# Bits of a hash made from a copy: ScalarE reads the bank, GpSimd compares

**Profiler page.** One profiled execution on the slowest core, in us unless ns is written; L12 is line 12 of the kernel. 1 busy time (PEld: TensorE's weight loads), 2 busy tenths in 40 slices (PEclk: granted clock), 3 DMA queues, 4 the chain that ended last, 5 costly groups with the idle time before them and its releaser, 6 DMA issues.

```text
span 789.4 us, 10771 instructions
## 1 busy us (share of the span) xinstructions
PE 760.3 (96%) x3744; PEld 648.6 (82%) x3744; DVE 359.6 (46%) x508; ACT 424.7 (54%) x779; POOL 417.9 (53%) x391
## 2 busy tenths in 40 slices
PE   3999999999999999999999999999999999999998
PEld 2898998998988777788888888888888888888886
DVE  3788888888877433333232432242222322222222
ACT  1677777777778444454444544454444544444443
POOL 4355586586675567745544445445444454454442
PEclk9999999999999999999999999999999999999999
DMA  5667668769764163333333333333333532443321
GB/s 155 166 147 192 151 152 200 167 148 202 171 154 120 53 164 95 94 93 104 85 105 95 93 106 93 95 93 94 107 97 90 160 94 93 106 141 101 95 79 53
DMA packets 50485, 94.86 MB, mean 120 GB/s; under 512 B 11136, under 2 KB 13184, under 8 KB 50432
## 3 DMA queue, kind: packets, MB, share of 16 engines
q1 hardware_dynamic: 50432, 94.18, 45.7%
HBM read 66.06 MB, written 3.24 MB: 88 GB/s over the span
## 4 chain that ended last, share of the span: by engine, by line
PE 68%; POOL 13%; issue 6%; DMA 5%; DVE 3%; SPq 3%; ACT 2%; POOLq 0%; ACTq 0%; DVEq 0%
PE ring L769 31%; PE ring L793 8%; PE trans L793 8%; PE trans L791 7%; PE ring L791 7%; DMA y_qk<-lo 5%; PE out_acc L752 3%; POOL lo L321 3%; PE trans L733 2%; POOL wi_lo L386 1%; POOL rest L366 1%; POOL wo_lo L391 1%; PE ring L721 1%; POOL hi L314 1%; POOL even L361 1%
## 5 line engine op out<-in xcount | busy, mean ns | idle before, releaser
L391 POOL TENSOR_TENSOR wo_lo<-w_raw,wo_hi 128x512 fp32r<-128x512 f32 x96 | 124.5, 1297 | 256.9 <-ACT wo_hi L523 256.9
L769 PE MATMUL ring<-x_hi,wi_hi 128*128 128x512 f32 x384 | 150.4, 392 | 2.6 <-POOL wi_lo L386 2.4
L769 PE MATMUL ring<-x_lo,wi_hi 128*128 128x512 f32 x384 | 149.5, 389 | 0.0
L769 PE MATMUL ring<-x_hi,wi_lo 128*128 128x512 f32 x384 | 149.4, 389 | 0.0
L530 ACT ACTIVATE act_raw<-ring 128x512 f32<-128x512 f32 x96 | 57.4, 598 | 139.7 <-PE ring L769 139.7
L386 POOL TENSOR_TENSOR wi_lo<-w_raw,wi_hi 128x512 fp32r<-128x512 f32 x96 | 127.3, 1326 | 4.5 <-ACT wi_hi L517 4.5
L487 ACT ACTIVATE probs<-ring,neg_max 128x768 f32<-128x768 f32 x96 | 86.7, 903 | 71.6 <-DVE neg_max L608 71.5
L608 DVE TENSOR_REDUCE neg_max<-ring 128x1 f32<-128x768 f32 x96 | 91.7, 955 | 44.1 <-PE ring L722 42.6
L658 DVE SCALAR_TENSOR_TENSOR act_raw<-act_raw,s_col 128x512 f32<-128x512 f32 x48 | 43.7, 910 | 139.9 <-ACT act_raw L530 139.9
L661 DVE SCALAR_TENSOR_TENSOR act_raw<-act_raw,ring 128x512 f32<-128x512 f32 x48 | 33.0, 688 | 156.3 <-ACT act_raw L530 156.3
L618 DVE TENSOR_TENSOR pt_lo<-trans,pt_hi 128x512 fp32r<-128x512 f32 x144 | 95.0, 680 | 3.7 <-ACT pt_hi L495 3.7
(11 more groups left out here) (83 smaller groups left out, 1320.3 us busy)
## 6 DMA issues: line engine op xcount, KB each, us to landing
w_raw<-in_w_in SPq DMA_DIRECT2D x96, 256.0 KB, 2.8
w_raw<-in_w_out SPq DMA_DIRECT2D x96, 256.0 KB, 2.6
raw<-in_qk SPq DMA_DIRECT2D x16, 384.0 KB, 3.4
x_qk<-hi SPq DMA_DIRECT2D x32, 192.0 KB, 4.2
y_qk<-hi SPq DMA_DIRECT2D x32, 192.0 KB, 4.7
y_qk<-lo SPq DMA_DIRECT2D x32, 192.0 KB, 4.9
inv_rows<-inv_dram SPq DMA_DIRECT2D x16, 384.0 KB, 4.8
v_raw<-in_v SPq DMA_DIRECT2D x16, 192.0 KB, 3.8
```

The lines of the kernel that those rows point to most:

```text
L391: g.tensor_tensor(wo_lo[u % 2][:], w_raw[:, (2 * u + 1) % RW], words(wo_hi[u % 2][:]), ALU.subtract).then_inc(wo_lo_done, 1)
L769: m = mm(hid[u % 2], a[u % 2][:, w], c[:, x], start=n == 0, stop=n == 3 * KT - 1)
```

**Starting point.**

- median of three runs: 792.04 us (791.16 to 792.33)
- the profiled execution: 791.15 us, its span 789.4 us
- TensorE busy: 760.3 us (96%)
- VectorE busy: 359.6 us (46%)
- ScalarE busy: 424.7 us (54%)
- GpSimd busy: 417.9 us (53%)
- granted TensorE clock: 1.0

**Reference program.**

```python
q_bits = (np.einsum('bhsd,dk->bhsk', q, proj) > 0)      # 16 heads, 768 tokens, 64 wide, 6 bits
k_bits = (np.einsum('bhsd,dk->bhsk', k, proj) > 0)
mask = q_bucket[:, :, :, None] == k_bucket[:, :, None, :]
scores = np.where(mask, scale * (q @ k.T), -1e9)
attn = softmax(scores)
x = (attn @ v)                                          # 1536 x 512
x = (s * relu(x @ w_in1) ** 2 + b) @ w_out1
h = x @ w_in2
out = (h * clip(h + 3, 0, 6) / 6) @ w_out2
```

**Patch.** VectorE's two comparisons per head are gone. ScalarE copies each half of the hash products into act_raw, a buffer that is free in the attention stage, and GpSimd makes the bits of both halves from the copies, in head h at t = 1 for head h + 1. TensorE waits for the copy, not for the bits, before it writes the bank again. GpSimd's subtraction for the low part of a pair of heads (x_low) moves from t = 5 of the even head to t = 1 of the next, odd one.

```diff
@@ -120,6 +120,8 @@
         threshold = sb("threshold", [ZR, 1])
         weight = sb("weight", [ZR, 1])
 
+
+        z = [act_raw[c][0:ZR, 0:HALF] for c in range(2)]
         s_col, b_col = sb("s_col", [P, 1]), sb("b_col", [P, 1])
 
         result = probs_all[:, 0:KT * DM].rearrange("p (m n) -> p m n", m=KT)
@@ -134,7 +136,7 @@
         proj_loaded, sb_loaded = sem("proj_loaded"), sem("sb_loaded")
         consts_done, cols_done, proj_step = sem("consts_done"), sem("cols_done"), sem("proj_step")
         scaled, hi_done, lo_done = sem("scaled"), sem("hi_done"), sem("lo_done")
-        z_ready, bits_done = sem("z_ready"), sem("bits_done")
+        z_ready, z_read, bits_done = sem("z_ready"), sem("z_read"), sem("bits_done")
         parts_placed, bits_placed = sems(2, "parts_placed"), sems(2, "bits_placed")
         scores_ready, max_done, exp_done = sem("scores_ready"), sem("max_done"), sem("exp_done")
         alike_done, flags_done = sem("alike_done"), sem("flags_done")
@@ -212,7 +214,7 @@
 
             def place_bits(h):
                 x, placed, rows = x_qk[h % 2], bits_placed[h % 2], slice(HD, XR)
-                sp.wait_ge(bits_done, 2 * h + 2)
+                sp.wait_ge(bits_done, h + 1)
                 sp.dma_start(words(x[rows, 0]), words(bits[0:2 * BITS])).then_inc(placed, 16)
                 sp.dma_start(words(x[rows, 1]), words(bits[KROW:ZR])).then_inc(placed, 16)
 
@@ -320,6 +322,15 @@
                     pool.wait_ge(z_ready, 2 * h)
                 g.tensor_tensor(lo[:], raw[h % 2][:], words(hi[:]), ALU.subtract).then_inc(lo_done, 1)
 
+            def hash_bits(h):
+                pool.wait_ge(z_read, 2 * h + 2)
+                if h:
+                    pool.wait_ge(bits_placed[(h - 1) % 2], ((h - 1) // 2 + 1) * 32)
+                for c in range(2):
+                    m = g.tensor_scalar(bits[:, c * HALF:(c + 1) * HALF], z[c], threshold[:], weight[:],
+                                        ALU.is_gt, ALU.mult)
+                m.then_inc(bits_done, 1)
+
             def values_high(h):
                 pool.wait_ge(v_loaded[h % 2], h // 2 * 16 + 16)
                 if h >= 2:
@@ -412,6 +423,7 @@
             scale_queries(0)
             split_high(0)
             split_low(0)
+            hash_bits(0)
             g.memset(words(pt_hi[:, :, P:BW]), 1.0).then_inc(ones_done, 1)
             g.memset(words(pt_lo[:, :, P:BW]), 0.0).then_inc(ones_done, 1)
             scale_queries(1)
@@ -425,8 +437,14 @@
                     scale_queries(h + 2)
                 if t == 0 and h % 2 == 0 and h >= 4:
                     normalise(pair)
+                if i == 4:
+                    hash_bits(1)
+                if t == 1 and h and h + 1 < NH:
+                    hash_bits(h + 1)
                 if t == 1 and h % 2 == 0 and h >= 4:
                     mean_of_values(pair)
+                if t == 1 and h % 2 and h >= 5:
+                    x_low((h - 5) // 2)
                 if t == 1 and h:
                     flags(h - 1)
                     inverses(h - 1)
@@ -438,8 +456,6 @@
                 if t == 5:
                     values_high(h)
                     values_low(h)
-                if t == 5 and h % 2 == 0 and h >= 4:
-                    x_low(pair)
                 if t == 5 and h % 2 and h >= 3:
                     add_rest((h - 3) // 2)
                 if i == NU - 6:
@@ -479,6 +495,12 @@
         def _(act):
             sc = nc.scalar
 
+            def hash_read(h, c):
+                act.wait_ge(z_ready, 2 * h + c + 1)
+                if h:
+                    act.wait_ge(bits_done, h)
+                sc.activation(z[c], out_acc[0:ZR, 0:HALF], ACT.Copy).then_inc(z_read, 1)
+
             def exponential(u):
                 at = slice(u, u + 1)
                 act.wait_ge(max_done, u + 1)
@@ -554,6 +576,8 @@
                             act.wait_ge(stored, blk * KT * 16)
                         sc.activation(result[:, m], acc[m][:], ACT.Copy).then_inc(copied_act, 1)
 
+            hash_read(0, 0)
+            hash_read(0, 1)
             for i in range(NU + LAG):
                 h, t = divmod(i, QT)
                 if t == 3 and h:
@@ -565,6 +589,12 @@
                 if i >= LAG:
                     for n in groups_of(i - LAG):
                         turned_high(n)
+                if i in (2, 3):
+                    hash_read(1, i - 2)
+                if t == 5 and h + 2 < NH:
+                    hash_read(h + 2, 0)
+                if t == 0 and h and h + 1 < NH:
+                    hash_read(h + 1, 1)
                 if t == 5 and h % 2 == 0 and 4 <= h:
                     x_high((h - 4) // 2)
                 if i == NU - 7:
@@ -596,13 +626,6 @@
         def _(dve):
             vec = nc.vector
 
-            def hash_bits(h, c):
-                dve.wait_ge(z_ready, 2 * h + c + 1)
-                if h:
-                    dve.wait_ge(bits_placed[(h - 1) % 2], ((h - 1) // 2 + 1) * 32)
-                vec.tensor_scalar(bits[:, c * HALF:(c + 1) * HALF], out_acc[0:ZR, 0:HALF], threshold[:], weight[:],
-                                  ALU.is_gt, ALU.mult).then_inc(bits_done, 1)
-
             def row_max(u):
                 dve.wait_ge(scores_ready, u + 1)
                 vec.tensor_reduce(neg_max[:, u:u + 1], scores_at(u), AX.XY, ALU.max, negate=True
@@ -631,21 +654,13 @@
                 vec.scalar_tensor_tensor(proj_w[rows, 1, cols], proj_raw[rows], sign, words(proj_w[rows, 0, cols]),
                                          ALU.mult, ALU.subtract).then_inc(proj_step, 1)
             dve.wait_ge(consts_done, 9)
-            hash_bits(0, 0)
-            hash_bits(0, 1)
             for i in range(NU + LAG + 1):
                 h, t = divmod(i, QT)
-                if i in (3, 4):
-                    hash_bits(1, i - 3)
-                if t == 0 and h and h + 1 < NH:
-                    hash_bits(h + 1, 0)
                 if i < NU:
                     row_max(i)
                 if i > LAG:
                     for n in groups_of(i - LAG - 1):
                         turned_low(n)
-                        if t == 0 and h + 1 < NH and n == groups_of(i - LAG - 1)[0]:
-                            hash_bits(h + 1, 1)
                 if t == 2 and h:
                     reciprocals(h - 1)
 
@@ -700,7 +715,7 @@
             def hash_products(h, c):
                 pe.wait_ge(lo_done, h + 1)
                 if h or c:
-                    pe.wait_ge(bits_done, 2 * h + c)
+                    pe.wait_ge(z_read, 2 * h + c)
                 if c == 0 and h >= 3:
                     pe.wait_ge(c1_read, h - 2)
                 cols = slice(c * HALF, (c + 1) * HALF)
@@ -741,7 +756,7 @@
                     pe.wait_ge(v_lo_done, h + 1)
                     if c == 0:
                         pe.wait_ge(ones_done, 2)
-                        pe.wait_ge(bits_done, 2 * min(h + 3, NH))
+                        pe.wait_ge(z_read, 2 * min(h + 3, NH))
                         if h:
                             pe.wait_ge(c1_read, h)
                     else:
```

**Estimate beforehand.** The prediction took TensorE to bound the attention stage, busy 28.96 us in a steady 30. Minus 4 us of its waits and plus 0.9 at the start left minus 3: 789.0 us, range 785.5 to 793.0.

**Effect.** Slower: a run takes 2.4% more time than it did.

The kernel with the change takes 810.92 us (median of four runs, 810.25 to 811.76), beside 792.18 us for the kernel before: 1.0237 of it, 95% interval 1.0219 to 1.0254, so slower by about 18.7 us. The prediction was 789.0 us with a range up to 793.0. The profiled execution took 811.76 us, its span 810.0 us. That span is 20.6 us longer than the one of the kernel before, so what is read from these two traces adds up to 20.6 us and not to the 18.7 us between the medians.

What follows compares the result with a forecast made beforehand.

Steps and rivals of the forecast that it cites:

- GpSimd's two operations at 1.1 us a head: Attention stage: making the bits on GpSimd was estimated at 1.1 us a head, from a 128x768 operation taking 0.91 us.
- GpSimd has room: Attention stage: GpSimd, busy 21.83 us in a steady 30 us, was said to have room for two more operations per head.
- The way to the other side: Attention heads: denominators late behind the second copy, reciprocals stalling row maxima, 0.5 us in fourteen heads: 799 us; slower 0.12.
- The gain that was forecast: Steady attention heads: about half of 8 us of TensorE's waits for banks over some fourteen heads would go, minus 4 us.
- the copies' effect on ScalarE's exponentials: ScalarE in the attention stage: the copies push exponentials and high parts back by up to 0.5 us each.
- The start was put at 0.9 us: Start of the attention stage: head 0's bits come later by two copies and two GpSimd operations replacing VectorE's two, plus 0.9.
- room on GpSimd above all in the 17.8 us: GpSimd's queue in the attention stage: a pair's low part no longer waits 17.8 us in order for ScalarE, giving room.

**Why the prediction was wrong.**

- **The main cause: GpSimd's comparison was priced at a third of its time.** The prediction put GpSimd's two operations at 1.1 us a head, from a plain two-factor product of 128x768 in 0.91 us. They take 3.3 us a head, 1.65 us each. With the same two operations multiplying in place of comparing, each took 0.655 us and the kernel 799.8 us in place of 810.9, 8.6 us above the kernel before beside it: some 10 of the 18.7 us lost. With the bits made by VectorE from ScalarE's copies the kernel took 798.1 us. The error was to read a time per element from one operation and give it to another: 0.91 us for 768 columns says nothing of a comparison. The Trainium skill, in GPSIMD Engine Reference, section 8 Key points, holds VectorE to be about twice as fast on elementwise work. By that alone two operations of 0.668 us on VectorE would be an estimated 2.7 us a head on GpSimd, nearer than 1.1; the trace shows still more, 1.65 us for 0.668.

- **"GpSimd has room" was judged by a share of busy time.** It was busy 21.8 us of 30, and 3.3 us per head of some 15 us brought it to 26 to 27.6. The room was not where the new work was put. In the profile after, GpSimd runs all but unbroken from 168.5 to 190.1 us on the chain that ended last, through the comparisons to the denominators, and VectorE waits for those at each reciprocal, 18.0 us over eleven heads.

- **The way to the other side was named and priced too low.** The prediction said that GpSimd would make the denominators late and VectorE's reciprocals would stall ahead of the row maxima, at 0.5 us a head, and gave slower a chance of 0.12. The stall came, 1.6 us a head (18.0 / 11). It is not the whole price: with the denominators made ahead of the comparisons the stall was gone, and the kernel still took 806.8 us, with GpSimd busy 26 to 26.9 us of 30 by the same work in another order.

- **The gain that was forecast did not come, and the copies cost more than it.** The prediction found 6.2 us of TensorE's waits for the transposes' banks in 165 us and expected half of it to go. With the bits made by VectorE from the copies, 0.3 us were left of it. But TensorE then waited 7.8 us for something new: the second half of the hash products needs the bank that ScalarE copies out, and that copy stood behind an exponential and two high parts. The prediction counted the copies' effect on ScalarE's exponentials and not who waits for the copies. With VectorE's comparisons kept and the copies moved ahead of the high parts, that new wait was gone, but 3.4 us of the transposes' wait were back, and the fifteen heads from first to last reciprocal took 219.2 us in place of 223.0, beside 220.1 in the kernel before. That is 0.9 us and not 8 or 4, read from one trace each; a kernel of the same speed as the one before (the low part moved alone) read 219.8. To take the comparisons from VectorE brought nothing that shows: with GpSimd multiplying in their place the fifteen heads took 223.2 us, as against 223.0. What it would bring with the copies early as well, no run shows.

- **The start was put at 0.9 us and cost 10.4.** The sum counted head 0's bits alone (its own terms, 1.0 + 1.1 - 1.3, give 0.8). It left out that GpSimd waits in order for the copies before it can split head 1, and that head 1's bits stand behind head 2's split, which waits 6.7 us for transfers. With the first two heads' bits on VectorE the kernel took 805.4 us in place of 810.9, and the first reciprocal came 6.2 us earlier. About 4 us of the start remain there. The trace with all bits on VectorE shows most of them: head 1's bits end at 30.40 us and not at 26.65. The second copy starts 1.2 us after its products, behind an exponential and two high parts, and takes 0.48 us; and the two comparisons that follow take 2.35 us, where the kernel before had one of 0.67 left to make. No run took these apart. With the whole change TensorE stood idle 5.64 us for head 1's bits, its granted clock fell to 0.50, and 1.8 of the 10.4 us came behind that; the prediction had no term for it.

- **The moved low part did no harm, and gave no room that counted.** The prediction found room on GpSimd above all in the 17.8 us that the low part no longer waits for ScalarE. Moved alone it gave 792.18 us beside 792.27, so that wait had not set the time; and with the whole change GpSimd waited 14.9 us for ScalarE's copies in its place.

The parts do not add exactly: each was removed from another mixture. What stays open is the split of the last 3.6 us, which were left with VectorE comparing and the copies early (795.9 beside 792.27), between the copies in the start, the clock there and VectorE's slow comparisons told of below.

**What to carry to other kernels.**

Before an operation moves to another engine, look for a row of that engine with the same operation, not only the same shape; where there is none, the price is a range, here 0.66 us (a product) to 1.65 us (a comparison), and the forecast has to hold at its upper end. Then follow the moved work in the new engine's queue: what stands behind it, and who waits for that. Splitting one step into a copy and a comparison also makes two waits of one, and the bank is now held until an engine with other duties ahead in its queue has come round to it.

**What the runs showed of the hardware that was not expected.**

A comparison on GpSimd costs 1.0 us more than a product on the same 44x384 tile with the same per-row operands (1.654 against 0.655 us). A trace of it was in the profile before: on 128x6 tiles GpSimd's two comparisons took 264 and 254 ns, a sum of the same shape 201.

With VectorE making the bits from ScalarE's copies, its comparison took 0.467 us on average from 90 to 255 us, less than the 0.668 us straight from the bank. With the copies moved ahead of ScalarE's high parts as well, the same operation averaged 0.717 us:

```profile
L629 DVE TENSOR_SCALAR bits<-act_raw,threshold,weight 44x384 fp32r<-44x384 f32 x20 | 13.6, 717 | 0.2
```

In the start of that second kernel two of them took 2.73 us, from 13.15 to 15.88 us:

```profile
13.15 2.73 DVE L629 TENSOR_SCALAR bits<-act_raw,threshold,weight 44x384 fp32r<-44x384 f32 x2 [3.97 <-ACT act_raw L497]
```

while GpSimd worked on two tiles of its own, to 15.66 us:

```profile
12.95 0.82 POOL L316 CAST hi<-raw 128x768 fp32r<-128x768 f32 x1 [4.13 <-DMA y_qk<-lo]
13.86 1.80 POOL L323 TENSOR_TENSOR lo<-raw,hi 128x768 fp32r<-128x768 f32 x1
```

With the copies in their first place, where the two started at 12.02 us and GpSimd at 12.88, they took 0.86 us. But head 1's two took 2.35 us there, from 28.05 us, while GpSimd worked on the same kind of tiles from 27.39 to 30.19 us. Straight from the bank, in the kernel before, none of 32 took more than 0.672 us. With the early copies the first row maximum began 3.0 us later (20.88 for 17.89): 1.9 of it are these longer comparisons, and they had begun 1.1 us later, the load of proj_raw having come 1.0 us later. The Trainium skill, in SBUF — State Buffer, section Who interferes with whom, states that VectorE in a two-port mode and GpSimd share a pair of ports, and that whoever issues first blocks the other for the whole instruction. The traces agree, with 2.73 and 2.35 us for 0.86 when GpSimd began first, but no run isolated it.
